# Earlier gathers and a reordered token placement in a fused delta-rule attention, top-1 expert layer and SiLU layer

**Profiler page.** How to read it: one execution, slowest core, us unless ns; L and a number is a source line. 1 busy time by engine, 2 the same in 40 slices (tenths; PEclk the granted TensorE clock), 3 DMA queues, 4 the chain that set the end, 5 groups by cost and what they waited for, 6 DMA issues and landing times.

```text
span 1019.1 us, 32577 instructions
## 1 busy us (share of the span) xinstructions
PE 949.1 (93%) x14016; PEld 886.2 (87%) x14016; DVE 641.2 (63%) x1563; ACT 417.0 (41%) x962; POOL 525.3 (52%) x653
## 2 busy tenths in 40 slices
PE   4899899898988589999999999999999999999997
PEld 3788788887777469999999999999999999999997
DVE  6877677776665587777767657757657758632000
ACT  3445444444443044263353344344335335326322
POOL 3235555555560056285376467458448449438533
PEclk9899999999999679999999999999999999999999
DMA  9322222211110040210300300220030040030000
GB/s 311 122 66 67 66 67 66 59 51 51 51 43 20 9 147 1 101 48 24 119 30 24 124 24 24 73 75 24 18 131 24 1 140 24 9 132 24 16 1 24
DMA packets 34767, 61.97 MB, mean 61 GB/s; under 512 B 3904, under 2 KB 23488, under 8 KB 34240
## 3 DMA queue, kind: packets, MB, share of 16 engines
q1 hardware_dynamic: 31552, 50.45, 15.3%
q0 software_dynamic: 3072, 9.44, 2.8%
HBM read 50.44 MB, written 9.44 MB: 59 GB/s over the span
## 4 chain that ended last, share of the span: by engine, by line
PE 62%; DVE 2%; POOL 2%; DMA 0%; issue 0%; ACT 0%; POOLq 0%; DVEq 0%
PE PS L1503 59%; POOL xgT L1139 1%; PE PS L1482 1%; PE PS L1469 1%; PE PS L1521 1%; DMA xg<-x_rows,idx 0%; POOL act_t L1139 0%; PE PS L1454 0%; POOL w_lo L1143 0%; DVE over L1319 0%; PE PS L1488 0%; DVE hits L1330 0%; POOLq L1004 0%; DVE cand L1348 0%; DVE delta L1338 0%
## 5 line engine op out<-in xcount | busy, mean ns | idle before, releaser
L1139 POOL TENSOR_TENSOR act_t<-whole,act_t 128x384 fp32r<-128x384 f32 x192 | 198.7, 1037 | 251.4 <-ACT whole L1212 250.5
L1206 ACT ACTIVATE act_t<-PS 128x384 fp32r<-128x384 f32 x192 | 94.4, 492 | 350.4 <-PE PS L1503 350.4
L1503 PE MATMUL PS<-w_out_hi,act_t 128*128 128x384 f32 x768 | 222.8, 345 | 0.5 <-POOL act_t L1139 0.5
L1503 PE MATMUL PS<-x2T,w_in_hi 128*128 128x384 f32 x768 | 219.1, 342 | 0.0
L1503 PEld LDWEIGHTS PS<-x2T,w_in_hi 128*128 128x128 f32 x768 | 141.4, 188 | 0.8 <-ACT x2T L1204 0.4
L1503 PEld LDWEIGHTS PS<-w_out_hi,act_t 128*128 128x128 f32 x768 | 139.7, 188 | 1.0 <-POOL act_t L1139 0.8
L1503 PE MATMUL PS<-w_out_lo,act_t 128*128 128x384 f32 x384 | 130.8, 341 | 0.0
L1503 PE MATMUL PS<-x2T,w_in_lo 128*128 128x384 f32 x384 | 130.7, 340 | 0.0
L1503 PE MATMUL PS<-xgT,w_hi 128*128 128x384 f32 x384 | 108.4, 341 | 2.3 <-POOL xgT L1139 1.7
L1503 PE MATMUL PS<-act_t,w_hi 128*128 128x384 f32 x384 | 105.7, 335 | 0.0
L1143 POOL TENSOR_TENSOR w_lo<-w_sb,w_hi 128x384 fp32r<-128x384 f32 x64 | 69.6, 1102 | 52.5 <-ACT w_hi L1217 52.5
(11 more groups left out here) (231 smaller groups left out, 1824.0 us busy)
## 6 DMA issues: line engine op xcount, KB each, us to landing
w_sb<-moe_w SPq DMA_DIRECT2D x16, 768.0 KB, 5.3
w_sb<-moe_w SPq DMA_DIRECT2D x8, 1536.0 KB, 10.1
k_in<-k_t SPq DMA_DIRECT2D x24, 192.0 KB, 3.1
KQ<-q_t SPq DMA_DIRECT2D x48, 96.0 KB, 2.2
v_in<-v_t SPq DMA_DIRECT2D x24, 192.0 KB, 2.6
x_rows<-ysb SPq DMA_DIRECT2D x48, 96.0 KB, 2.2
w_in<-moe_w_in SPq DMA_DIRECT2D x1, 3072.0 KB, 12.7
w_out<-moe_w_out SPq DMA_DIRECT2D x1, 3072.0 KB, 21.0
```

Source lines behind the costliest of these rows:

```text
L1139: nc.gpsimd.tensor_tensor(lo, whole_of(t), hi.bitcast(F32), ALU.subtract).then_inc(rest_ok, 1)
L1206: nc.scalar.activation(hi, src, func).then_inc(hi_ok, 1)
L1503: ins = mm(o, a, b, start=start, stop=stop, skip_group_check=True)
```

**Starting point.**

| what | value |
|---|---|
| time, median of 3 runs (lowest to highest) | 1024.1 us (1023.48 to 1026.54) |
| the profiled execution: its own time, and its span in the trace | 1020.81 us, 1019.1 us |
| PE busy | 949.1 us (93%) |
| DVE busy | 641.2 us (63%) |
| POOL busy | 525.3 us (52%) |
| ACT busy | 417.0 us (41%) |
| mean granted TensorE clock | 0.979 of full speed |
| share of PE in the chain that ended last | 62% |
| PE busy, 338 to 362 us | 13.88 of 24.00 us at clock 0.50 |
| PE busy, 366 to 376 us | 6.34 of 10.00 us at clock 0.88 |
| PE busy, 376 to 386 us | 9.73 of 10.00 us at clock 1.00 |

**Task.**

```python
for t in range(S):                       # B, H, S, D = 4, 8, 768, 48; k_n = k / |k|
    y[:, :, t] = q[:, :, t] @ state
    v_old = state^T @ k_n[:, :, t]
    state = state + beta[:, :, t] * outer(k_n[:, :, t], v[:, :, t] - v_old)
x = y as rows of 3072 tokens x 384
logits = x @ w_gate                      # 3072 x 8
for idx in argsort(-logits.flatten()):   # greedy: each token to one expert, 384 tokens each
    tok, e = idx // 8, idx % 8
    if assigned[tok] < 0 and counts[e] < 384: assigned[tok] = e; counts[e] += 1
for e in range(8):
    out[mask_e] = relu(x[mask_e] @ w1[e]) @ w2[e]      # 384 -> 1024 -> 384
h = out @ w_in                                         # 384 -> 2048
return (h * sigmoid(h)) @ w_out
```

**Modification.** GpSimd's program has the three gathers of the first turn ahead of all rests of w1, after a wait for the stores of y that SyncE had before the end of the attention block. The last step's two logits copies are shared between ScalarE and VectorE. In route, tok3 is filled by a product and a subtraction that come behind the first one-hot block; TensorE waits for them (tok_ok) before its first placement matmul. tok3 holds the token numbers of each block of 128 slots by themselves, so that the index is made from the placement by one copy and one operation in place of a subtraction of neighbouring blocks. tok3 has 7 places per tile instead of 3: 0 to 2 are multiplied, 3 and 6 are inputs of the subtraction. Two operations of the digit search have a broadcast tensor operand in place of a scalar operand. ysb and y_st are allocated in program() and handed over.

```diff
                     load_q(n + 3)
             store(NT - 1)
             sp.wait_ge(w_ld, 32)
-            for p in range(2):
-                sp.wait_ge(y_st[p], 32 * NT // 2)
 
         @block.gpsimd
         def _(pool):
...
             def take_logits(n):
                 act.wait_ge(lg_ps, n + 1)
                 c = n // 2
-                for b in range(2):
+                for b in range(2 if n < NT - 1 else 1):
                     m = (2 * (n % 2) + b) * (S // C) + c // 2
                     copy(logits[CH * (c % 2):CH * (c % 2) + CH, m, :], PS[rows(b), 7, DM:DM + E]).then_inc(lg_sb, 1)
 
...
                 if nxt:
                     take_p4(n + 1)
                 take_s(n)
+            dve.wait_ge(lg_ps, NT)
+            c = (NT - 1) // 2
+            nc.vector.tensor_copy(logits[CH * (c % 2):CH * (c % 2) + CH, NT - 1, :], PS[rows(1), 7, DM:DM + E]).then_inc(lg_sb, 1)
 
         @block.tensor
         def _(pe):
...
     nc.gpsimd.tensor_copy(k["iota16"][:, :], k["iota_i"][:, :]).then_inc(shaped, 1)
     nc.gpsimd.tensor_copy(k["iota_h"][:, :, :], k["iota_i"][:, :].unsqueeze(2).to_broadcast([C, C, HOT])).then_inc(shaped, 1)
     nc.gpsimd.tensor_copy(k["tok"][:, :, :], k["tok_i"][:, :, :]).then_inc(shaped, 1)
-    nc.gpsimd.tensor_copy(k["tok3"][:, :, 0, :], k["tok_i"][:, :, :]).then_inc(shaped, 1)
+    nc.gpsimd.tensor_copy(k["tok3"][:, :, 6, :], k["tok_i"][:, :, :]).then_inc(shaped, 1)
     nc.gpsimd.tensor_copy(k["tri16"][:, :], up_f[:, :]).then_inc(shaped, 1)
 
 
-def experts(nc, x_rows, w1, w2, w_in_hi, w_in_lo, w_out_hi, w_out_lo, out, logits, identf, up_f, rc, PS):
+def experts(nc, x_rows, w1, w2, w_in_hi, w_in_lo, w_out_hi, w_out_lo, out, logits, identf, up_f, rc, PS, y_st):
 
 
     ctx = ExitStack()
...
                     out=out, out_offset=bass.IndirectOffsetOnAxis(ap=idx[k % 2][:, j:j + 1], axis=0),
                     in_=osb[:, j, :], in_offset=None).then_inc(out_st, 16)
 
-            for q in range(2):
-                split_w1(0, q)
+            for p in range(2):
+                pool.wait_ge(y_st[p], 32 * NT // 2)
             for j in range(MT_TOK):
                 gather(0, j)
-            split_w1(0, 2)
+            for q in range(3):
+                split_w1(0, q)
             for d in range(KD):
                 rest(("T", 0, d))
             for k in range(E):
...
                         chain(v.tensor_scalar(delta[:, :], dig_i[:, :], 8, 28, ALU.bitwise_xor, ALU.logical_shift_left))
                         v.tensor_scalar(negs[:, :], neg[:, :], 1, None, ALU.logical_shift_right).then_inc(dv, 1)
                         chained["n"] += 1
-                        chain(v.tensor_scalar(base16[:, :], digit_i[:, 1, :], delta[:, 0:1], None, ALU.bitwise_xor))
-                        chain(v.tensor_scalar(cand16[:, :], base16[:, :], negs[:, 0:1], None, ALU.bitwise_xor))
+                        chain(v.tensor_tensor(base16[:, :], digit_i[:, 1, :], delta[:, 0:1].to_broadcast([C, CANDS]), ALU.bitwise_xor))
+                        chain(v.tensor_tensor(cand16[:, :], base16[:, :], negs[:, 0:1].to_broadcast([C, CANDS]), ALU.bitwise_xor))
                     else:
                         chain(v.tensor_tensor(cand16[:, :], base16[:, :], delta[:, 0:1].to_broadcast([C, CANDS]), ALU.bitwise_xor))
 
...
                 chain(v.scalar_tensor_tensor(GQf[:, 1, :], at[:, NT:2 * NT], float(CAP), GQf[:, 1, :], ALU.is_lt, ALU.mult))
                 chain(v.scalar_tensor_tensor(at[:, :], at[:, :], 1000.0, GQf.rearrange("p a m -> p (a m)"), ALU.add, ALU.mult))
                 chain(v.scalar_tensor_tensor(slot[:, :], at[:, 0:NT], -1000.0, at[:, NT:2 * NT], ALU.add, ALU.add))
-                v.tensor_scalar(past[:, :, 0], slot[:, :], float(C), None, ALU.is_ge).then_inc(dv, 1)
+                v.tensor_scalar(past[:, :, 1], slot[:, :], float(C), None, ALU.is_ge).then_inc(dv, 1)
                 chained["n"] += 1
-                chain(v.tensor_scalar(past[:, :, 1], slot[:, :], float(2 * C), None, ALU.is_ge))
-                v.tensor_tensor(tok3[:, :, 1:MT_TOK, :], tok[:, :, :].unsqueeze(2).to_broadcast([C, NT, 2, 2]),
-                                past[:, :, :].unsqueeze(3).to_broadcast([C, NT, 2, 2]), ALU.mult).then_inc(dv, 1)
-                chained["n"] += 1
-                chain(v.scalar_tensor_tensor(lane[:, :], past[:, :, 0], -float(C), slot[:, :], ALU.mult, ALU.add))
+                chain(v.tensor_scalar(past[:, :, 0], slot[:, :], float(2 * C), None, ALU.is_ge))
                 at_lane = lane16 if r == 0 else lane
-                chain(v.scalar_tensor_tensor(at_lane[:, :], past[:, :, 1], -float(C), lane[:, :], ALU.mult, ALU.add))
+                chain(v.scalar_tensor_tensor(lane[:, :], past[:, :, 1], -float(C), slot[:, :], ALU.mult, ALU.add))
+                chain(v.scalar_tensor_tensor(at_lane[:, :], past[:, :, 0], -float(C), lane[:, :], ALU.mult, ALU.add))
                 for h in range(NT // HOT):
                     part = slice(HOT * h, HOT * h + HOT)
                     if r == 0:
...
                         v.tensor_tensor(hot[:, part, :], iota16[:, :].unsqueeze(1).to_broadcast([C, HOT, C]),
                                         lane[:, part].unsqueeze(2).to_broadcast([C, HOT, C]), ALU.is_equal).then_inc(hot_ok, 1)
 
+                    if h == 0:
+                        chain(v.tensor_tensor(tok3[:, :, 0:4:3, :], tok[:, :, :].unsqueeze(2).to_broadcast([C, NT, 2, 2]),
+                                              past[:, :, :].unsqueeze(3).to_broadcast([C, NT, 2, 2]), ALU.mult))
+                        v.tensor_tensor(tok3[:, :, 1:3, :], tok3[:, :, 3:7:3, :], tok3[:, :, 0:4:3, :], ALU.subtract).then_inc(tok_ok, 1)
+
                 def mark():
                     chain(v.scalar_tensor_tensor(left.rearrange("p m e -> p (m e)"), tmp[:, :, :].rearrange("p m e -> p (m e)"),
                                                  -BIG, W.rearrange("p m e -> p (m e)"), ALU.mult, ALU.add))
...
                     mark()
                 dve.wait_ge(hot_used, NT // HOT * (r + 1))
                 placed = PS[:, 4, 4 * NT:4 * NT + 2 * MT_TOK].rearrange("p (s a) -> p s a", a=2)
-                v.tensor_copy(idx_f[:, MT_TOK - 1, :], placed[:, MT_TOK - 1, :]).then_inc(dv, 1)
-                chained["n"] += 1
-                chain(v.tensor_copy(idx_s[:, :, :], placed))
-                chain(v.tensor_tensor(idx_f[:, 0:MT_TOK - 1, :], idx_s[:, 0:MT_TOK - 1, :], idx_s[:, 1:MT_TOK, :], ALU.subtract))
+                chain(v.tensor_copy(idx_s[:, :], placed[:, :, 1]))
                 if r >= 2:
                     dve.wait_ge(out_st, 16 * MT_TOK * (r - 1))
-                v.scalar_tensor_tensor(idx[r % 2][:, :], idx_f[:, :, 0], float(C), idx_f[:, :, 1], ALU.mult, ALU.add).then_inc(idx_ok, 1)
+                v.scalar_tensor_tensor(idx[r % 2][:, :], placed[:, :, 0], float(C), idx_s[:, :], ALU.mult, ALU.add).then_inc(idx_ok, 1)
                 if r == 0:
                     mark()
 
...
                 else:
                     h = i - 1
                     pe.wait_ge(hot_ok, NT // HOT * r + h + 1)
+                    if h == 0:
+                        pe.wait_ge(tok_ok, r + 1)
                     for j in range(HOT):
                         m = HOT * h + j
-                        last = mm(PS[:, 4, 4 * NT:4 * NT + 2 * MT_TOK], hot0[:, :, m] if r == 0 else hot[:, m, :], tok3[:, m, :, :].rearrange("p s a -> p (s a)"),
+                        last = mm(PS[:, 4, 4 * NT:4 * NT + 2 * MT_TOK], hot0[:, :, m] if r == 0 else hot[:, m, :], tok3[:, m, 0:MT_TOK, :].rearrange("p s a -> p (s a)"),
                                   start=(m == 0), stop=(m == NT - 1), skip_group_check=True)
                     last.then_inc(hot_used, 1)
 
```

More of the change, by code:

```diff
@@ L45, in busy, with attention @@
         nc.tensor.matmul(PS[:, bank, 0:DM], w[:, 0, 0:C], w[:, 0, :], start=True, stop=True, skip_group_check=True)
-def attention(nc, k_t, v_t, q_t, beta_t, wg, x_rows, logits, identf, up_f, rc, PS, wi, wo, w_in, w_in_hi, w_in_lo, w_out, w_out_hi, w_out_lo):
+def attention(nc, k_t, v_t, q_t, beta_t, wg, x_rows, logits, identf, up_f, rc, PS, ysb, y_st, wi, wo, w_in, w_in_hi, w_in_lo, w_out, w_out_hi, w_out_lo):
     ctx = ExitStack()
@@ L91, in attention @@
         St = [[sb(f"St{g}{p}", [C, 2, DM // 2]) for p in range(2)] for g in range(2)]
-        ysb = [sb(f"ysb{p}", [C, DM]) for p in range(2)]
         xT = sb("xT", [C, KD, C])
@@ L105, in attention @@
         q_ld = [sem(f"q_ld{p}") for p in range(3)]
-        y_st = [sem(f"y_st{p}") for p in range(2)]
         sq_ok = sem("sq_ok")
@@ L914, in routing_constants @@
         "incl": sb("incl", [C, 2 * NT]),
-        "tok3": sb("tok3", [C, NT, MT_TOK, 2], F16),
+        "tok3": sb("tok3", [C, NT, 7, 2], F16),
         "digit_i": sb("digit_i", [C, DIGITS, CANDS], I32),
@@ L1051, in experts @@
         hot0 = hot[:, :, :].rearrange("p m c -> p (m c)").rearrange("p (c m) -> p c m", m=NT)
-        idx_f = sb("idx_f", [C, MT_TOK, 2])
```

(9 more changed lines are left out.)

**Outcome.** About level: a run takes 0.46% less time than it did.

The changed kernel took 1024.12 us (median of 20 executions, 1017.29 to 1033.34) beside 1027.82 us for the kernel before (20 executions, 1023.48 to 1034.80). The ratio is 0.9954, with a 95% interval of 0.9938 to 0.997: faster by 0.46%, about 4.7 us. (The ratio leaves out the one slow execution, of 1033.34 us, and isn't the quotient of the two medians, which lie 3.7 us apart.) The profiled execution took 1019.77 us, with a span of 1018.0 us.

The account below looks back on a forecast made before the run. TensorE, almost never idle from about 376 us, was taken as the bound, so only an earlier expert start counts: 0.6 us from the index and about 0.1 ahead of it, 0.7 to 1 in all, giving 1023.3 us (1020.6 to 1025.8).

Parts of the forecast that it names:

- that side: The outcome that the changed kernel is faster by over 0.3%, given a chance of 0.08.
- TensorE is almost never idle after 376 us: Expert phase to the end: an earlier start moves the end by as much; nothing else in the change moves it far.
- The two index operations: Before the first gather: 0.97 and 0.94 us become under 0.3 each, one goes; index ready about 1.6 us earlier.
- The first transposed tile: Start of the expert phase, at 371.63: can come forward by at most 0.7 us unless w2 lands earlier; 0.6 counted.
- the correction: First gather, 4.51 us to landing: issued earlier it meets more of the w2 load, so not all 1.6 us is gained.
- ScalarE's roundings of w2: Ahead of the first transposed tile: two roundings, 1.57 us, wait for w2's landing at 369.36 and limit the tile's start.
- Moving the wait for the stores: End of the attention: the stores' wait moved to GpSimd gains nothing more, as ScalarE was done no earlier.
- the shared logits copies: Last step of the attention: one logits copy moves beside the other, gaining half of 0.34 us.
- Tensor operands in the digit search: Digit search: two operations with a tensor operand save 0.1 us.
- Placement: One-hot blocks: token product (0.26 us) leaves the path, the subtraction holds back next blocks about 0.5; sum 0.2 us longer.
- The rival: Added 0.5 us between one-hot blocks stalls TensorE in seven later rounds: 3.5 us, 1026.8 us; slower by over 0.3%: chance 0.04.

**Why the prediction was right or wrong.**

The forecast was 1023.3 us, 0.7 to 1 us gained, and most likely within 0.3%. The direction was right, and the changed kernel's 1024.12 us lies in the range of 1020.6 to 1025.8, but that is luck: the forecast started from three executions with a median of 1024.1 us, and the kernel before turned out at 1027.8. The forecast gain of 0.7 to 1 us, taken from there, would have given 1026.8 to 1027.1, outside the range. The size was wrong. The gain is 0.46% (interval 0.3 to 0.62%), and the chance given to that side was 0.08.

**The main cause of the gain is where the expert tiles lie in SBUF, which the prediction did not consider.** Allocating ysb ahead of the attention and making tok3 larger moved all expert tiles (the SBUF buffers of the expert phase) up by 3,424 bytes a partition. A turn of the expert loop takes 79.53 us with them there and 80.06 us without, whatever the instructions: 80.06 in the kernel before, 80.05 with all instructions changed and the tiles put back, 79.53 in the changed kernel, 79.52 with the old instructions and only the tiles moved. From the first turn's SiLU stage to the end that is 3.9 us (620.14 against 616.28). Nearly all of the difference is in the matmuls of the SiLU stage (0.48 of the 0.53 us of a turn), at full clock in both and with only 0.2 us of TensorE's waits removed.

The step that failed is the sentence of the prediction that TensorE is almost never idle after 376 us, "and nothing else in this change can move it far". That an engine is busy without a break says that no wait can be taken out of it; it doesn't say that its operations keep their pace. The diff moved one allocation and enlarged another, and the prediction put that at nothing without a reason; the runs show 3.9 us for it.

Point by point, the rest:

- The two index operations, held by GpSimd, were to be 1.6 us shorter with the gathers first. The two that are left took 0.16 us each, and the index came 6.9 us after the number of the first expert in all three traces with the changed instructions, against 8.5 or 8.6 us in four of the five with the old ones (7.6 in the fifth, where w1's rests started so late that they held only the last operation). Right; the new operations also read no more than one operand from SBUF, and which of the two was needed was not tried.
- The first transposed tile was to come 0.6 us sooner, as the load of w2 takes part of it back. From the expert number to that tile's rounding, the five traces with the old order took 15.2, 16.9, 16.6, 16.0 and 16.8 us, the three with the new order 16.1, 14.9 and 16.9: 0.3 us less on average, within the scatter. The direction of the correction was right and its size too small. The prediction took ScalarE's roundings of w2 as the limit; in the changed kernel ScalarE was done with them at 372.99 and then waited 1.50 us for the transposes, which wait for the last of the three gathers. That one landed 14.5 to 14.7 us after the expert number with the old order and 14.0, 14.5 and 14.7 us with the new, so the earlier index hardly brought the rows sooner. Beside it GpSimd's first gather, now its first work in the phase, starts 0.93 us after the index and not 0.29. The weight loads had the DMA engines 90% busy from 364 to 370 us before; that they are what sets the landing, as the prediction argued, was not tried. From the last landing to the rounding it was 0.61 us before and 1.60 after, where the transposes ran at half clock.
- Moving the wait for the stores was to gain nothing, since "ScalarE was done no earlier", and the shared logits copies 0.17 us. The handover became 0.77 us shorter, 2.12 to 1.35 us from the start of the last logits matmuls to the first expert work. The reason was wrong, and the trace of the kernel before shows it: ScalarE was done at 336.85, while SyncE, which had waited 1.6 us for the stores, came to the end of the block at 337.49. That wait cost the 0.64 us between the two, and the shared copies account for the rest, 0.1 us. No run has one of the two alone.
- Tensor operands in the digit search: 0.1 us forecast, 0.14 us measured (18.75 to 18.61 us from the first expert work to the expert number).
- Placement was to be 0.2 us longer: 6.21 us from the expert number to the end of the placement matmuls before, 6.49 after. Right, and already in the 1.56 us by which the index came sooner.
- The rival, that the added VectorE work makes TensorE wait in the seven later rounds, did not come about: no wait of TensorE on the token numbers is listed after 376 us, and the turns are no longer with the new instructions (80.05 us) than with the old.

Sum: 3.9 us by the addresses, 0.9 by handover and digit search, about 0.3 by the earlier gathers, 5.1 us in all; measured 4.7 (3.1 to 6.4). In a second set of executions the changed kernel gained 9 us (ratio 0.9913, 0.9885 to 0.9942, so 6 us at least), which this account doesn't cover. Its trace has the same turns to 0.01 us and the same handover, so what is missing lies elsewhere, and it stays open. The attention is where single traces differ most: it ended at 335.6 to 348.6 us in the three traces that have all its tiles where they lay, and at 338.4 and 347.5 in the two of the changed kernel, so the traces can't say whether the change made it shorter.

With all the new instructions and the tiles put back, the program took 1028.99 us beside 1030.86 (ratio 0.9989, 0.9967 to 1.0011). With the old instructions and only the tiles moved, it took as long as before (ratio 1.0004, 0.9981 to 1.0028). That doesn't speak against the addresses. In the traced execution, in the second turn, one 3-column VectorE operation was held for 2.83 us behind three GpSimd operations, TensorE waited 2.16 us and ran at half clock for 3.4 us after it, and the turn took 3.8 us more than with one operand of that operation in PSUM. With that operand moved, the same tiles gave 0.9942 (0.9914 to 0.9971).

What stays open: why the addresses matter. Of the expert phase's tiles, act_t holds the activations that the second matmul of each stage reads, and x2T the transposed input of the SiLU stage. Moving act_t alone shortened a turn by 0.07 us, x2T and act_t by 0.22, all expert tiles by 0.53, so it is no single tile. The absolute place of a tile isn't enough to tell the pace either: with act_t at the same address, the matmuls of act_t and w2 took 12.96 us a turn when w2 had stayed in place and 12.76 when it had moved along, against 12.80 before. This suggests that the places of the tiles in relation to each other count. What they share was not found.

**What to carry to other kernels.**

Where a diff moves, adds or grows an allocation, every tile behind it changes its place, and with a loop that runs at 100% of one engine that alone was worth 0.4% here (3.9 us), and moving one tile by itself made some matmuls shorter and others longer: time a version with the old instructions and the new addresses before the gain is put down to the instructions. Compare executions by marks inside the trace (one turn, one handover), which repeat to a few hundredths of a us, where whole runs scatter by several us. A small VectorE operation with both inputs in SBUF, beside back-to-back GpSimd work, can be held for one of its operations or for all of them; one operand in PSUM took the hold away here.

**What the runs showed of the hardware.**

- The pace of the matmuls depends on where in SBUF the tiles lie: 79.53 or 80.06 us for one turn at a granted clock of 1.00, by a shift of 3,424 bytes. In that turn the output matmuls of the SiLU stage start 176.2 ns apart on average before and 173.4 ns after (pauses over 200 ns, where other matmuls come between, left out).
- The Trainium skill, "SBUF — State Buffer", section "SBUF: two separate sides", states that PE and ACT never wait on anyone. The clause is about other engines and not about addresses, so the 0.53 us neither agree with it nor contradict it: no run here shows whether another engine's access is involved.
- A 3-column operation on VectorE with both inputs in SBUF was held by GpSimd in the second turn of all seven traces that have it, each time with three GpSimd operations of about 1 us in a row beside it. In five it took 0.76 to 0.85 us and got in after the first of them; these started 0.20 to 0.28 us after that first operation had. In two it took 2.83 and 2.86 us, until the third was over; these started 0.14 and 0.11 us after it. Why is not known. With one operand in PSUM it took 0.17 us beside the same work. The two long holds cost TensorE a wait of 2.2 us each; its clock fell to half for 3.4 us after the one (granted clock 0.83 over ten us) and stayed at 1.00 after the other.
- GpSimd's first gather of the phase started 0.93 us after its index where it was the engine's first work, and 0.30 us after it where two other operations had run. What the difference of 0.63 us is was not tried.
